# Window-attention scores for two units at a time, exp two units ahead, and reordered waits at the seams of a fused attention and mixture-of-experts kernel

### Which function is being tuned?

```python
# attention: batch 2, 8 heads, 768 positions, head_dim 64, 4 sinks, window 128
scores = scale * q @ k.T
keep = is_sink | ((rel >= 0) & (rel < window))
scores = where(keep, scores, -1e9)
a = exp(scores - max(scores)); a = a / (sum(a) + 1e-9)
x = (a @ v)                                   # reshaped to 1536 tokens x 512
# top-1 mixture of 8 experts, 512 -> 1024 -> 512
logits = normed(x) @ normed(expert_emb).T / tau
expert_idx = argmax(logits); gate_w = softmax(logits)[expert_idx]
for e in range(8):
    mask = expert_idx == e
    out[mask] = gate_w[mask] * (relu(x[mask] @ w1[e]) @ w2[e])
# dense layer 512 -> 2048 -> 512
h = out @ w_in
return maximum(0.01 * h, h) @ w_out
```

### What was edited?

On TensorE the scores of units u+2 and u+3 are issued in a row at every even unit u, where those of u+1 were issued at every unit; ScalarE takes the exponential two units ahead, where it took it one ahead. The value logits, the routing steps and their waits move by one unit. At the start there are fewer filler transposes. After the last unit, VectorE makes one of the four early one-hot matrices that ScalarE made, the list takes it last, and `ids` is computed ahead of the rest of the block table. Two steps of the tables move ahead of the low parts of the first block. At the dense stage's start all four chunks are transposed first, the last block's result is split in a high and a low float32r part (`last_hi`, `last_lo`) and added by two float32r matmuls per chunk in place of one float32 matmul, and the last two chunks of the dense stage's first weight are split after that. The diff is cut; left out are declarations of tiles and semaphores, RANKS_AT and LIST_AT (each one higher), the wait of GpSimd for `slots_done`, and the argument that `listed` gets.

```diff
@@ -651,10 +654,10 @@
             def early_places():
 
                 act.wait_ge(early_slots, 1)
-                for i in range(EARLY.stop):
+                for i in range(EARLY.stop - 1):
                     act.activation(gmask[:, i * P:(i + 1) * P], number[:, :], ACT.Square, scale=-1.0, bias=slot[:, 1, i:i + 1])
                 act.drain()
-                for i in range(EARLY.stop):
+                for i in range(EARLY.stop - 1):
                     act.activation(in_place[:, i, :], gmask[:, i * P:(i + 1) * P], ACT.Relu, scale=back[:, i:i + 1],
                                    bias=away[:, i:i + 1]).then_inc(early_placed, 1)
 
@@ -684,9 +687,10 @@
                 for u in range(UNITS):
                     for h in range(2):
                         copy_pT(u, h)
-                    if u + 1 < UNITS:
-                        for h in range(2):
-                            exp_tile(u + 1, h)
+                    for ahead in ((1, 2) if u == 0 else (2,)):
+                        if u + ahead < UNITS:
+                            for h in range(2):
+                                exp_tile(u + ahead, h)
                     if u % 2 == 0 and u > 3:
                         squares(u // 2 - 2)
                     chunk_after(u)
...
-                        next_weights(range(14, 16))
+                        if par == 0:
+                            next_weights(range(14, 16))
+                        else:
+                            with act.If(e0 < E - 2):
+                                next_weights(range(14, 16))
...
+            act.wait_ge(yev_done, total + 1)
+            for c in range(CD):
+                act.activation(last_hi[:, c * P:(c + 1) * P], y_sb[:, c * P:(c + 1) * P], ACT.Copy).then_inc(last_hi_done, 1)
             y_high(0, range(CD), yT0_ps)
+            for j in range(14, 16):
+                high(j, hiA, E - 1)
...
@@ -853,11 +866,11 @@
                     pe.wait_ge(qk_in[n % 2], 32 * (n // 2 + 1))
                 if u > 1:
                     pe.wait_ge(mask_done, 2 * (u - 2) + h + 1 + AHEAD)
-                if h == 0 and i == 5 and n + 1 < PAIRS:
-                    pe.wait_ge(ve_copied, n + 2 + AHEAD)
-                if h == 1 and u == RANKS_AT + 3:
+                if h == 0 and i == 1 and n > 0:
+                    pe.wait_ge(ve_copied, n + 1 + AHEAD)
+                if h == 1 and u == RANKS_AT + 4:
                     pe.wait_ge(rank_read, 1)
-                if h == 1 and u == LIST_AT + 3:
+                if h == 1 and u == LIST_AT + 4:
                     pe.wait_ge(list_read, 1)
...
@@ -968,33 +981,38 @@
                 pe.wait_ge(oh_done, 3)
                 ranks(late_ps, LATE, True).then_inc(rank_done, 1)
                 keep_busy(8, pT_ps[0])
-                for i in range(EARLY.stop):
+                for i in range(EARLY.stop - 1):
                     pe.wait_ge(early_rows, i + 1)
                     pe.wait_ge(early_placed, i + 1)
                     listed(i)
                 for i in range(LATE.start, QT):
                     pe.wait_ge(placed_done, 11 + i - LATE.start)
-                    mm = listed(i)
+                    listed(i)
+                pe.wait_ge(early_rows, EARLY.stop)
+                pe.wait_ge(placed_done, 11 + QT - LATE.start)
+                mm = listed(EARLY.stop - 1, True)
                 mm.then_inc(rows_done, 1)
                 keep_warm(2)
 
             def banded_path():
-                for h in range(2):
-                    scores(0, h)
+                def two_units(u):
+
+                    for t in range(4):
+                        scores(u + t // 2, t % 2)
+
+                two_units(0)
                 for u in range(UNITS):
                     n, i = u // QT, u % QT
-                    if u + 1 < UNITS and u != 1:
-                        for h in range(2):
-                            scores(u + 1, h)
+                    if u % 2 == 0 and 0 < u < UNITS - 2:
+                        two_units(u + 2)
                     if u == 0:
-                        keep_busy(11, bank[6])
+                        keep_busy(6, bank[6])
                     for h in range(2):
                         transposes(u, h)
                     if u == 0:
-                        keep_busy(5, bank[6])
+                        keep_busy(2, bank[6])
                         experts_transposed()
-                        for h in range(2):
-                            scores(2, h)
+                        two_units(2)
                         pe.wait_ge(enT_done, 1)
                         value_logits(0, 0, 0, 16, ve0_ps)
...
-                    if i == 2 and n + 1 < PAIRS:
-                        pe.wait_ge(mask_done, 2 * (u + 1) + 1 + AHEAD)
+                    if i == 3 and n + 1 < PAIRS:
+                        pe.wait_ge(mask_done, 2 * (u + 2) + 1 + AHEAD)
                         value_logits(n + 1, (n + 1) % 2, (n + 1) % HP, 16 * ((n + 1) // 2 + 1))
                     if u == RANKS_AT:
-                        pe.wait_ge(mask_done, 2 * (u + 1) + 2 + AHEAD)
+                        pe.wait_ge(mask_done, 2 * (u + 2) + 2 + AHEAD)
                         first_ranks()
                     if u == LIST_AT:
-                        pe.wait_ge(mask_done, 2 * (u + 1) + 2 + AHEAD)
+                        pe.wait_ge(mask_done, 2 * (u + 2) + 2 + AHEAD)
                         first_list()
...
 
-                pe.matmul(yT0_ps[c][:, :], y_sb[:, c * P:(c + 1) * P], last_at[:, :], start=False, stop=True).then_inc(ytr_done, 1)
+                at = slice(c * P, (c + 1) * P)
+                pe.wait_ge(last_lo_done, c + 1)
+                pe.matmul(yT0_ps[c][:, :], last_hi[:, at], last_at[:, :], start=False, stop=False)
+                pe.matmul(yT0_ps[c][:, :], last_lo[:, at], last_at[:, :], start=False, stop=True).then_inc(ytr_done, 1)
...
             pe.wait_ge(xlo_done, total * CD + CD)
-            first_y_transposed(0)
-            first_y_transposed(1)
+            for c in range(CD):
+                first_y_transposed(c)
             pe.wait_ge(last_done, TB // P)
-            pe.wait_ge(yev_done, total + 1)
-            last_added(0)
-            last_added(1)
-            for c in (2, 3):
-                first_y_transposed(c)
+            for c in range(CD):
                 last_added(c)
...
+                in_places(slice(EARLY.stop - 1, EARLY.stop))
                 table(3)
                 dve.drain()
                 table(4)
                 dve.tensor_scalar(one_block[:, :], nblk[:, 0:1], 1.0, None, ALU.is_equal)
+                dve.wait_ge(rows_done, 2)
+                dve.tensor_tensor(ids[:, :], list_0[:, :], list_ps, ALU.subtract).then_inc(ids_done, 1)
                 dve.drain()
                 table(5)
...
                 table(6)
                 slots_of_blocks(0)
                 dve.drain().then_inc(table_done, 1)
-                dve.wait_ge(rows_done, 2)
-                dve.tensor_tensor(ids[:, :], list_0[:, :], list_ps, ALU.subtract).then_inc(ids_done, 1)
-                dve.drain()
...
-                    if u == RANKS_AT + 1:
+                    if u == RANKS_AT + 2:
                         first_batch(3)
-                    if u == LIST_AT + 1:
+                    if u == LIST_AT + 2:
                         first_batch(9)
                     if 0 < u < UNITS - 1:
                         mask_unit(u + 1)
-                    if u % QT == 3 and u // QT + 1 < PAIRS:
+                    if u % QT == 4 and u // QT + 1 < PAIRS:
                         value_logits_copied(u // QT + 1)
...
+            slots_of_blocks(1)
+            last_block(1)
+            dve.drain()
             for c in range(CD):
                 dve.wait_ge(xhi_done, c + 1)
                 dve.tensor_tensor(xT_lo[:, c, :], xT0_ps[c], xT_hi[:, c, :].bitcast(F32), ALU.subtract).then_inc(xlo_done, 1)
-            for step in range(1, 5):
+            for step in range(2, 5):
                 slots_of_blocks(step)
                 last_block(step)
-                dve.drain()
+                if step < 4:
+                    dve.drain()
             dve.drain().then_inc(slots_done, 1)
-            dve.drain().then_inc(last_ids_done, 1)
...
+                        if par == 0:
+                            next_weights(range(5, 16))
+                        else:
+                            next_weights(range(5, 14))
+                            with dve.If(e0 < E - 2):
+                                next_weights(range(14, 16))
...
+            for c in range(CD):
+                at = slice(c * P, (c + 1) * P)
+                dve.wait_ge(last_hi_done, c + 1)
+                dve.tensor_tensor(last_lo[:, at], y_sb[:, at], last_hi[:, at].bitcast(F32),
+                                  ALU.subtract).then_inc(last_lo_done, 1)
             y_low(0, range(CD), yT0_ps)
+            for j in range(14, 16):
+                low(j, hiA, loA, (E - 1) * 16 + j + 1, split_done[j // 4])
```

(26 more changed lines are left out.)

### Where does the old version spend its time?

The page is one execution under the profiler, slowest core; times in us unless marked ns, Lnnn a source line. Parts: engine busy times, 40 slices in busy tenths (PEclk is TensorE's granted clock), DMA queues, the critical chain, the costliest instruction groups (busy, mean ns, idle before and its releaser), DMA issues.

```text
span 623.9 us, 10898 instructions
## 1 busy us (share of the span) xinstructions
PE 609.7 (98%) x3167; PEld 492.6 (79%) x3168; DVE 291.1 (47%) x796; ACT 304.2 (49%) x704; POOL 99.8 (16%) x231
## 2 busy tenths in 40 slices
PE   7999999988999999999999999999999999999997
PEld 6777777775888888878888788888788888788886
DVE  4355587675851366396174743333422223322222
ACT  3677877864852467496275743332422123322222
POOL 4100010014422242354242200000000000000000
PEclk8999999998999999999999999999999999999999
DMA  8366666532891183679165660000400000100001
GB/s 317 113 242 228 229 208 223 172 95 65 282 342 36 49 311 121 241 241 367 48 218 174 195 203 1 0 2 0 136 0 0 0 0 0 67 0 0 0 0 67
DMA packets 38279, 77.83 MB, mean 125 GB/s; under 512 B 2588, under 2 KB 14876, under 8 KB 37732
## 3 DMA queue, kind: packets, MB, share of 16 engines
q1 hardware_dynamic: 35156, 67.36, 31.5%
q0 software_dynamic: 2800, 9.18, 4.0%
q10 hardware_dynamic: 288, 0.88, 0.4%
HBM read 65.36 MB, written 12.06 MB: 124 GB/s over the span
## 4 chain that ended last, share of the span: by engine, by line
PE 87%; DVE 4%; ACT 3%; issue 2%; DVEq 1%; DMA 1%; POOL 0%; ACTq 0%; SPq 0%
PE bank L1080 22%; PE bank L1082 21%; PE bank L1081 21%; PE bank L863 5%; PE bank L876 4%; PE bank L902 3%; PE bank L903 3%; PE bank L844 2%; PE bank L1111 2%; ACT hiB L727 1%; PE bank L912 1%; PE bank L1068 1%; DVE loB L1690 1%; ACT hiA L727 1%; PE bank L1141 1%
## 5 line engine op out<-in xcount | busy, mean ns | idle before, releaser
L801 ACT ACTIVATE g_sb<-bank 128x512 f32<-128x512 f32 x48 | 28.7, 598 | 144.4 <-PE bank L1082 144.3
L1764 DVE TENSOR_TENSOR g_sb<-g_sb,bank 128x512 f32<-128x512 f32 x48 | 33.0, 688 | 139.4 <-ACT g_sb L801 139.4
L1080 PE MATMUL bank<-yT_hi,hiA 128*128 128x512 f32 x192 | 75.9, 395 | 0.0
L1080 PE MATMUL bank<-hiB,gT_hi 128*128 128x512 f32 x192 | 75.4, 393 | 0.4 <-DVE gT_lo L1766 0.2
L1082 PE MATMUL bank<-yT_hi,loA 128*128 128x512 f32 x192 | 74.9, 390 | 0.0
L1081 PE MATMUL bank<-loB,gT_hi 128*128 128x512 f32 x192 | 74.8, 390 | 0.0
L1081 PE MATMUL bank<-yT_lo,hiA 128*128 128x512 f32 x192 | 74.8, 390 | 0.0
L1082 PE MATMUL bank<-hiB,gT_lo 128*128 128x512 f32 x192 | 74.8, 390 | 0.0
L1690 DVE TENSOR_TENSOR loB<-raw,hiB 128x512 fp32r<-128x512 f32 x80 | 50.9, 689 | 22.3 <-ACT hiB L727 22.3
L1298 DVE CUSTOM_DVE_ANT_0 p_sb<-bank,mask 128x288 f32<-128x288 f32 (+1 forms) x96 | 37.5, 428 | 34.1 <-PE bank L863 31.2
L1766 DVE TENSOR_TENSOR gT_lo<-g_sb,gT_hi 128x512 fp32r<-128x512 f32 x48 | 33.3, 693 | 33.5 <-ACT gT_hi L804 33.5
(11 more groups left out here) (245 smaller groups left out, 1202.0 us busy)
## 6 DMA issues: line engine op xcount, KB each, us to landing
raw<-in_w SPq DMA_DIRECT2D x32, 1024.0 KB, 7.0
v_flat<-in_v SPq DMA_DIRECT2D x8, 584.0 KB, 7.6
raw<-in_w_in SPq DMA_DIRECT2D x4, 1024.0 KB, 5.4
raw<-in_w_out SPq DMA_DIRECT2D x4, 1024.0 KB, 9.2
vT_sb<-in_vT SPq DMA_DIRECT2D x8, 448.0 KB, 6.4
k_sb<-in_kT SPq DMA_DIRECT2D x7, 480.0 KB, 4.6
x_tokens<-xc SPq DMA_DIRECT2D x24, 128.0 KB, 2.2
y_in<-y_tokens SPq DMA_DIRECT2D x12, 256.0 KB, 4.4
```

Of the source, the lines that this page charges most:

```text
L1080: pe.matmul(ps, lhs_hi, rhs_hi, start=first_, stop=False)
L1764: dve.tensor_tensor(g_sb[f % 2][:, :], g_sb[f % 2][:, :], g_ps[f % 2][:, :], ALU.max).then_inc(leaky_done, 1)
```

### How fast was the old version?

| | us |
|---|---|
| median of 3 timed runs | 625.25 (625.18 to 625.47) |
| the profiled execution's own time | 625.59 |
| its span in the profile | 623.9 |
| TensorE (PE) busy, share of the span | 609.7, 98% |
| VectorE (DVE) busy | 291.1, 47% |
| ScalarE (ACT) busy | 304.2, 49% |
| granted TensorE clock, mean | 0.994 of full |
| PE busy in 0 to 20 / 140 to 160 of the span | 16.25 / 17.35 |

### Did it help?

New time over old: 1.0164, so slower.

The changed kernel is slower: 635.69 us (634.23 to 637.95, 4 runs) against 625.21 us (625.15 to 625.47), a ratio of 1.0164, 95% interval 1.0139 to 1.019. The profiled execution took 634.23 us, its span is 632.5 us.

A forecast was written before the change was run, and what follows sets the result against it. TensorE was taken to set attention's pace, ScalarE next busiest. Gains of 4.6 + 0.8 + 0.9 + 1.0 + 0.5 = 7.8 us, less about 1 us for ScalarE, gave 618.5 us, with 8 chances in 10 between 616.0 and 622.0.

The forecast's parts named there:

- 4.6 us won by pairs of scores in attention: Attention on TensorE: two units' scores in a row pay the half-height shape's 0.2 us once; about 23 pairs give 4.6 us.
- I expect no new wait: Attention loop: exp two units ahead gives the transposes more slack, so no new wait was expected.
- 0.2 us won by each undisturbed pair: Scores on TensorE: going into and out of the half-height shape costs 0.2 us, paid once per pair.
- the sum: Whole kernel: gains of 4.6 + 0.8 + 0.9 + 1.0 + 0.5 = 7.8 us, before about 1 us off for ScalarE.
- The rival that I named: Attention: paired scores run into the previous unit's mask; 11.5 us lost against 7.8 won, 629 us; chance of slower 0.04.
- The discount of 1 us: ScalarE, busy 17.75 of 20 us in attention: about 1 us taken off the gains for coming close to its limit.
- The seams: Behind the last unit and at the dense stage's start: terms of 0.8, 0.9 and 1.0 us, 2.7 us forecast.
- an earlier list and gather: Behind attention: reordered token list read, one matrix taken from ScalarE, about 0.8 us earlier, and the first gather with it.
- TensorE's wait for the low part of the hidden layer: Before 156.02 us: TensorE idles 1.58 us; moving two table steps into VectorE's idle time removes about 0.9 us.
- the last block's addition: Dense stage's start: float32r matmuls for four chunks take some 1.8 us in place of nearly 4; 1.0 us kept.
- The start: Kernel start: fewer filler transposes give about 0.5 us.

### Why was the prediction wrong?

**What decided it.** I forecast 618.5 us, with 4.6 us won by pairs of scores in attention; the kernel took 635.69 us, 10.5 us more than before. The main cause is the fixed order of VectorE's work against pairs of scores. VectorE finishes the output of a group (two units), for which it waits on values that TensorE has only just computed, and then makes the masks of the next units. A block of scores needs the PSUM banks that the mask of two units before it reads. With single scores that mask was long done. With pairs the second block is issued two units earlier than before (the first one unit), and the mask it needs stands behind that output, only one short unit without scores after those values. In the changed kernel a pair held TensorE from 64.06 to 66.16 us, 2.10 us, while VectorE idled 1.20 us for the values, spent about a microsecond on the output and only then made the masks. With nothing changed but the output moved one step later, behind the next mask, the same pair took 1.17 us, six units took 14.16 us in place of 16.26, and the kernel took 626.35 us (624.05 to 631.63). Of the 2.10 us per six units, 0.93 are this pair, 0.48 another (1.65 us, from 59.67 to 61.32, against 1.17), and 0.61 the value logits, which also wait for a mask (69.48 us, where 68.87 would have followed without a gap): 2.02 in all. With the whole attention loop put back and the seams kept, the kernel took 624.07 us.

**"I expect no new wait".** This is the step that failed. I gave exp two units ahead as its reason, and looked only at ScalarE, busy 17.75 of 20 us; VectorE, busy 15.45 of 20, I did not follow. VectorE had slack on average, but not at the place: what counted was which instruction stands ahead of the mask on VectorE and what that one waits for. VectorE works in the order of its list: in the changed kernel it is idle 1.20 us for the values, with masks behind them that need nothing of these values. The Trainium skill says so too ("PSUM — Partial Sum Buffer", Engine vs sequencer instructions: the queues of ScalarE, VectorE and GpSimd are "strict FIFO"), and this trace agrees: the first mask starts at 64.58 us, behind the output at 64.26.

**0.2 us won by each undisturbed pair, as scores go in and out of the half-height shape once instead of twice: right, where pairs were undisturbed.** Two single blocks cost 2 x 0.68 us and a gap of about 0.09 us before most of them; an undisturbed pair costs 1.17 us. In 18 units without routing, the kernel with the output moved gains 44.80 - 42.48 = 2.32 us, 0.26 us for each of nine pairs. The Trainium skill names a cost at this place ("TensorEngine Tiling (Array Packing)", Key Properties: changing the tiling mode drains TensorE). The saving is of that kind, as blocks of 64 rows are entered and left half as often; no run here separates a drain from other costs at the same place.

**Even without the wait the sum would not have come.** I multiplied by all 23 pairs. In the 18 units with the first batch's routing the kernel with the output moved took 49.32 us, against 46.86 before: 2.46 us lost, which eats the 2.32 us won. In the last six of these units moving the output brought nothing: 18.40 us, against 18.37 in the changed kernel and 16.20 before. The trace has VectorE in routing work from 109.00 and 110.78 us, and the mask that TensorE waits 1.58 us for behind it. That the routing work is the cause there is argued from this trace, and no run tells whether the pairs or the new places of the routing steps bring it about. Pairs halve the number of moments at which scores are asked for, and each needs two masks at once.

**The rival that I named had the right mechanism and too small a chance.** I had written that scores in pairs could run into the mask of the unit before them, at 0.5 us for each of 23 pairs and 629 us in all, and gave slower a chance of 0.04. It was that, with 0.93 us for one pair in three, 0.48 us for another and the value logits on top, which I hadn't counted: 5.97 us in nine pairs (48.45 against 42.48 us with the output moved), 0.66 each. The 629 us also took for granted 7.8 us of gains that did not come in full, and said nothing of what holds the mask up. The way to see it was to follow one unit around the loop on VectorE: group output at odd steps, mask at the next, and what each waits for. I did not.

**ScalarE.** The discount of 1 us was for ScalarE near its limit. It played hardly a part: with exp put back to one unit ahead, pairs kept, the kernel took 635.83 us, the same as changed, and the changed kernel's waits of TensorE for ScalarE's copies from 15 to 150 us add up to 0.8 us.

**The seams, that is the reordered work behind the last unit and at the dense stage's start: 2.7 us forecast, about 1.4 to 2.0 us measured.** With the attention loop put back alone, the kernel took 624.07 us (623.3 to 626.82) against 625.46. For an earlier list and gather I had counted 0.8 us: the list was read 1.0 us earlier, but the gathered block was transposed only 0.13 us earlier, so that term failed. For TensorE's wait for the low part of the hidden layer I had counted 0.9 us: its idle time fell from 1.58 to 0.57 us. But the table steps that were moved now stand ahead of the low part of the first block. With attention put back TensorE waits 0.49 us for that part, where it did not wait before, and only 0.59 us of the two terms is left at the first product with the hidden layer; in the changed kernel it is 1.04 us of 1.7. For the last block's addition I had counted 1.0 us: the stretch from the end of the experts to the first matmul with the second dense weight became 0.86 us shorter. The float32r matmuls do start 0.22 to 0.31 us apart, but the first now waits 0.57 us for its low part.

**The start: 0.5 us forecast, not shown.** The first value logits began at 13.07 us against 13.55, and at the third unit's transposes both kernels are at 17.77 us, the changed one with the scores of two more units issued. But the first value logits began at 13.49 and 14.93 us in two other kernels with the old start, and at 13.10 and 13.84 us in two with the new one. This spread is larger than the term.

### What carries over to other kernels?

Issuing the same work in bigger portions on the bottleneck engine asks for its inputs earlier and together. Before doing so, walk the other engines' fixed order around one period: for each input, what stands ahead of it in its own queue, and which result of the bottleneck that waits for. Busy shares of 70 to 90% don't answer it. And moving a blocker later isn't free either: here the same output that blocked a mask also came ahead of a store and the loads behind it, and moving it in the kernel with single scores cost 7 us (632.59 against 625.46).

### What did the runs show that I had not expected?

- The view of waits understates such a loss. From 15 to 150 us it books 7.7 us of waits for masks on TensorE, and attention lost 10.58 us; a pair with a booked idle time of 0.28 us took 0.93 us longer. The distance between starts shows it in full, as ends of matmuls are modelled.
- Reading the list of tokens 1.28 us earlier, with the attention loop put back (141.17 against 142.45 us), brought the transposes of the gathered block only 0.35 us forward (146.42 against 146.77): from the issue of the gather to TensorE it took 4.69 us in place of 3.77. The runs don't tell why.
- The kernel with pairs and the later output spreads more, 624.05 to 631.63 us in 10 runs, than the kernel with single scores, 623.3 to 626.82 in 10 on the same chip. The slowest of them ran at a mean granted clock of 0.985 and the other nine at 0.992 to 1.0; what else varies was not found.
